# Routed MLP behind linear attention: the first group's queries loaded in 1 KB pieces

## What was changed

The queries of the first group are loaded by head pair, four loads in which one piece is four neighbouring tokens of one head (1 KB), into a place that the weights take later. Partition p then holds tokens 4p to 4p+3; tile t is every fourth token. VectorE copies tiles 0 and 2 and ScalarE tiles 1 and 3 out of it, once all four loads are in. The turned and normalised tiles are written to every fourth column, so that the group's columns are in order again, and the halves of the first product read and write two columns of every four. On TensorE the three query turns 1 to 3 come ahead of the fourth key-value run.

```diff
--- before.py
+++ after.py
@@ -108,6 +108,9 @@
 
 
 
+        with nc.sbuf_tensor("q_raw", [P, 2 * 4 * KC * F], F32) as over_weights:
+            pass
+        q_raw = over_weights[:, 8 * KC * F - TILES * D:8 * KC * F]
         weights = [sb(f"weights{n}", [P, 4 * KC * F], F32R) for n in range(2)]
         w_in_sb = weights[0][:, :].rearrange("p (c s k f) -> p c s k f", c=CH, s=2, k=KC)
         w_out_sb = weights[1][:, :].rearrange("p (c s d) -> p c s d", c=CH, s=2)
@@ -346,6 +349,7 @@
 
 
         passed = sem("passed")
+        q_by_dve, q_by_act = sem("q_by_dve"), sem("q_by_act")
 
 
         OWN = 2 * CH
@@ -437,12 +441,18 @@
                 eng.dma_start(to[low:high, :, 0:steps, :].rearrange("p h j d -> p h (j d)"),
                               rows.rearrange("b h (p j) d -> p (b h) (j d)", p=SP)).then_inc(signal, 16)
 
-        def fetch_q(eng, a, t, q_to, signal):
-            for batch, lo, hi in q_parts(a, t):
-                first_row = a.c * GROUP + t * P + lo - batch * S
-                rows = q[batch:batch + 1, :, first_row:first_row + hi - lo, :]
-                eng.dma_start(q_to[lo:hi, :].rearrange("p (h d) -> p h d", h=H),
-                              rows.rearrange("b h s d -> s (b h) d")).then_inc(signal, 16)
+        def fetch_q_first(eng, hp):
+            rows = q[0:1, PAIR * hp:PAIR * (hp + 1), 0:GROUP, :]
+            eng.dma_start(q_raw[:, hp * D:(hp + 1) * D].rearrange("p (h x) -> p h x", h=PAIR),
+                          rows.rearrange("b h (p j) d -> p (b h) (j d)", j=TILES)).then_inc(first_q_in[hp], 16)
+
+        def q_raw_of(t):
+
+            return q_raw.rearrange("p (h j d) -> p j h d", h=H, j=TILES)[:, t, :, :]
+
+        def of_first_tile(ap, t):
+
+            return ap.rearrange("p k (n j) -> p k n j", j=TILES)[:, :, :, t]
 
         def fetch_q_blocks(eng, a, t, hp, signal):
             for batch, lo, hi in q_parts(a, t):
@@ -845,10 +855,14 @@
                 for part in range(parts):
                     if c == 0:
                         pe.wait_ge(x_lo_done, m.count(TILES, TILES // parts * (part + 1)))
-                    tokens = slice(GROUP // parts * part, GROUP // parts * (part + 1))
+                    tiles = slice(TILES // parts * part, TILES // parts * (part + 1))
+                    h_to, x_from = ps_h[c % 2], x
+                    if parts > 1:
+                        h_to = ps_h[c % 2].rearrange("p (n j) -> p n j", j=TILES)[:, :, tiles]
+                        x_from = [x[s][:, :, :].rearrange("p k (n j) -> p k n j", j=TILES)[:, :, :, tiles] for s in range(2)]
                     for k_ in range(KC):
-                        last = product3(ps_h[c % 2][:, tokens], [w_in_sb[:, c, s, k_, :] for s in range(2)],
-                                        [x[s][:, k_, tokens] for s in range(2)], k_ == 0, k_ == KC - 1)
+                        last = product3(h_to, [w_in_sb[:, c, s, k_, :] for s in range(2)],
+                                        [x_from[s][:, k_] for s in range(2)], k_ == 0, k_ == KC - 1)
                 last.then_inc(h_ps, 1)
 
             def second_product(m, c):
@@ -961,18 +975,22 @@
                 last.then_inc(signal, 1)
 
 
-            for hp in range(2):
-                pe.wait_ge(kv_in[hp], 32)
+            def multiply_first_kv(hp):
+                pe.wait_ge(kv_in[hp] if hp < 2 else first_kv_in[hp - 2], 32)
                 multiply_kv(hp, k_first[hp], v_first[hp])
+
+            def transpose_first_q(t):
+                pe.wait_ge(q_by_act if t % 2 else q_by_dve, t // 2 + 1)
+                transpose_tile(ps_qT_first[t], q_first[t], qT_ps)
+
+            multiply_first_kv(0)
+            multiply_first_kv(1)
             pe.wait_ge(made, 5)
-            pe.wait_ge(first_q_in[0], 16)
-            transpose_tile(ps_qT_first[0], q_first[0], qT_ps)
-            for hp in range(2, HP):
-                pe.wait_ge(first_kv_in[hp - 2], 32)
-                multiply_kv(hp, k_first[hp], v_first[hp])
+            transpose_first_q(0)
+            multiply_first_kv(2)
             for t in range(1, TILES):
-                pe.wait_ge(first_q_in[t], 16)
-                transpose_tile(ps_qT_first[t], q_first[t], qT_ps)
+                transpose_first_q(t)
+            multiply_first_kv(3)
             pe.wait_ge(kv_done, 1)
             for t in range(TILES):
                 pe.wait_ge(qT_done, t + 1)
@@ -1183,10 +1201,14 @@
 
 
             first = Group(0)
-            for t in range(TILES):
-                fetch_q(act, first, t, q_first[t], first_q_in[t])
+            for hp in range(HP):
+                fetch_q_first(act, hp)
             for n in range(2):
                 fetch_own_piece(act, n)
+            for hp in range(HP):
+                act.wait_ge(first_q_in[hp], 16)
+            for t in (1, 3):
+                act.activation(heads_of(q_first[t]), q_raw_of(t), ACT.Copy).then_inc(q_by_act, 1)
             for t in range(TILES):
                 act.wait_ge(qT_ps, t + 1)
                 act.activation(qT_first[t], chunks(ps_qT_first[t][:, :]), ACT.Copy).then_inc(qT_done, 1)
@@ -1198,7 +1220,7 @@
             act.wait_ge(const_in, 48)
             for t in range(TILES):
                 act.wait_ge(xT_ps, t + 1)
-                act.activation(xT[0][0][:, :, t * P:(t + 1) * P], chunks(ps_xT_first[t][:, :]), ACT.Copy,
+                act.activation(of_first_tile(xT[0][0][:, :, :], t), chunks(ps_xT_first[t][:, :]), ACT.Copy,
                                scale=g_col[:, 0:1]).then_inc(x_hi_done, 1)
             for n in range(4, SPLIT_AHEAD):
                 split_own_piece(n)
@@ -1488,6 +1510,10 @@
                     dve.wait_ge(entries_done, r.count(1, 1))
                 assert step == end, (what, step)
 
+            for hp in range(HP):
+                dve.wait_ge(first_q_in[hp], 16)
+            for t in (0, 2):
+                dve.tensor_copy(heads_of(q_first[t]), q_raw_of(t)).then_inc(q_by_dve, 1)
             dve.wait_ge(made, MADE)
 
             dve.wait_ge(kv_ps, HP)
@@ -1501,7 +1527,7 @@
             dve.wait_ge(const_in, 48)
             for t in range(TILES):
                 dve.wait_ge(x_hi_done, t + 1)
-                hi, lo = (x[:, :, t * P:(t + 1) * P] for x in xT[0])
+                hi, lo = (of_first_tile(x[:, :, :], t) for x in xT[0])
                 dve.scalar_tensor_tensor(lo, chunks(ps_xT_first[t][:, :]), g_col[:, 0:1], hi.bitcast(F32), ALU.mult,
                                          ALU.subtract).then_inc(x_lo_done, 1)
 
```

## The program it belongs to

```python
def _attn_ref(q, k, v, g_norm):                       # q, k, v: 8 batches, 8 heads, 576 tokens, 64
    kv = np.einsum('bhsd,bhse->bhde', k, v)
    out = np.einsum('bhsd,bhde->bhse', q, kv)
    rms = np.sqrt(np.mean(out * out, axis=-1, keepdims=True) + 1e-06)
    return (out / rms * g_norm).astype(np.float32)

def _moe_ref(x, w_in, w_out):                         # x: 4608 x 512, d_ff 2048
    g = np.maximum(x @ w_in, 0.0) ** 2
    return g @ w_out

def _moe2_ref(x, modality_id, w_gate, modality_bias, w1, w2):   # 8 experts of 512 x 1024 x 512
    logits = x @ w_gate + modality_bias[modality_id]
    e_idx = np.argmax(logits, axis=1)
    probs = softmax(logits)
    gate_w = probs[np.arange(N), e_idx]
    for e in range(E):
        mask = e_idx == e
        out[mask] = gate_w[mask, None] * (np.maximum(x[mask] @ w1[e], 0.0) @ w2[e])
    return out
```

## Where the time went without the edit

| | before |
| --- | --- |
| time, median of 3 runs | 1372.0 us (1371.12 to 1374.06) |
| profiled execution's own span | 1369.3 us |
| TensorE (PE) busy | 1340.1 us, 98% of the span |
| VectorE (DVE) busy | 832.7 us, 61% |
| ScalarE (ACT) busy | 551.0 us, 40% |
| GpSimd (POOL) busy | 502.8 us, 37% |

### One profiled run, no edit

How to read it: one execution, slowest core, us unless ns; L and a number is a source line. 1 busy time by engine, 2 the same in 40 slices (tenths; PEclk the granted TensorE clock), 3 DMA queues, 4 the chain that set the end, 5 groups by cost and what they waited for, 6 DMA issues and landing times. The chain is left out here.

```text
span 1369.3 us, 21186 instructions
## 1 busy us (share of the span) xinstructions
PE 1340.1 (98%) x6823; PEld 1099.9 (80%) x6823; DVE 832.7 (61%) x1795; ACT 551.0 (40%) x1097; POOL 502.8 (37%) x589
## 2 busy tenths in 40 slices
PE   5999999999999999999999999999999999999997
PEld 5887887887888888878887887877788888888886
DVE  3476574574573674664665755556666666666665
ACT  3443334334233233333333333334455454455543
POOL 2643232222132232132232234504555555555551
PEclk9999999999999999999999999999999999999999
DMA  8644636666666566567564565966995113851270
GB/s 233 187 109 150 200 113 206 190 133 205 188 144 202 164 152 212 162 146 213 147 161 150 145 159 173 280 220 170 330 355 205 50 46 132 300 198 48 76 262 21
DMA packets 224809, 237.50 MB, mean 173 GB/s; under 512 B 100142, under 2 KB 143054, under 8 KB 224722
## 3 DMA queue, kind: packets, MB, share of 16 engines
q1 hardware_dynamic: 173042, 210.67, 50.3%
q0 software_dynamic: 9472, 19.96, 4.6%
q10 hardware_dynamic: 42208, 5.79, 2.6%
HBM read 148.07 MB, written 89.30 MB: 173 GB/s over the span
## 5 line engine op out<-in xcount | busy, mean ns | idle before, releaser
L689 POOL TENSOR_TENSOR stage<-stage,stage_hi 128x512 f32<-128x512 f32 x128 | 171.9, 1343 | 534.6 <-ACT stage_hi L1158 534.4
L1515 DVE TENSOR_TENSOR g_sb<-g_sb 128x512 f32<-128x512 f32 x144 | 101.8, 707 | 297.5 <-ACT g_hi L1215 292.8
L1213 ACT ACTIVATE g_sb<-ps_h 128x512 f32<-128x512 f32 x144 | 86.1, 598 | 448.7 <-DVE g_lo L1519 221.8
L834 PE MATMUL ps_h<-xT_hi,weights 128*128 128x512 f32 (+1 forms) x580 | 230.5, 397 | 0.0
L834 PE MATMUL ps_y<-g_hi,weights 128*128 128x512 f32 x576 | 228.0, 396 | 0.0
L836 PE MATMUL ps_h<-xT_hi,weights 128*128 128x512 f32 (+1 forms) x580 | 225.7, 389 | 0.0
L835 PE MATMUL ps_h<-xT_lo,weights 128*128 128x512 f32 (+1 forms) x580 | 225.3, 388 | 0.0
L836 PE MATMUL ps_y<-g_hi,weights 128*128 128x512 f32 x576 | 224.4, 390 | 0.0
L835 PE MATMUL ps_y<-g_lo,weights 128*128 128x512 f32 x576 | 224.3, 389 | 0.0
L1243 ACT ACTIVATE kv_sb<-ps_h 32x256 f32<-32x256 f32 x384 | 143.9, 375 | 120.3 <-PE ps_h L1010 109.4
L1010 PE MATMUL ps_y<-weights,xT_hi 128*128 128x512 f32 x656 | 176.9, 392 | 0.7 <-DVE xT_lo L1695 0.7
(11 more groups left out here) (267 smaller groups left out, 1723.8 us busy)
## 6 DMA issues: line engine op xcount, KB each, us to landing
stage<-in_moe_w SPq DMA_DIRECT2D x128, 256.0 KB
w_hi<-stage_hi SPq DMA_DIRECT2D x128, 256.0 KB
w_lo<-stage SPq DMA_DIRECT2D x128, 256.0 KB
weights<-w_hi SPq DMA_DIRECT2D x32, 1024.0 KB
weights<-w_lo SPq DMA_DIRECT2D x32, 1024.0 KB, 7.3
rows<-y_sb SPq DMA_DIRECT2D x36, 256.0 KB, 8.5
k_sb<-in_k SPq DMA_DIRECT2D x28, 160.0 KB, 3.4
v_sb<-in_v SPq DMA_DIRECT2D x28, 160.0 KB, 3.3
```

Of the source, the lines that this page charges most:

```text
L689: pool.tensor_tensor(stage[n % 2][:, :], stage[n % 2][:, :], stage_hi[n % 2][:, :].bitcast(F32), ALU.subtract).then_inc(split_lo, 1)
L834: pe.matmul(out_ap, lhs[0], rhs[0], start=start, stop=False)
L1213: act.activation(g_sb[:, :], ps_h[c % 2][:, 0:GROUP], ACT.Relu).then_inc(h_read, 1)
L1515: dve.tensor_tensor(g_sb[:, :], g_sb[:, :], g_sb[:, :], ALU.mult).then_inc(g_done, 1)
```

## Expected

TensorE hardly stops from about 32 us, so the first big product's start was taken to move the end equally; -1.4 - 0.6 + 0.3 + 1.2 = -0.5 us gave 1371.5 us, range 1369.3 to 1374.0.

## On the chip

The edit hardly moved the run time (+0.31%).

The change makes the kernel slower: 1377.8 us median of 8 runs (1374.4 to 1380.6) against 1373.0 us (8 runs, 1371.1 to 1376.7) for the kernel before on the same chip, a ratio of 1.0031 with a 95% interval of 1.0017 to 1.0046, which is 2.3 to 6.3 us. On another, less quiet chip 12 runs, against 29 of the kernel before, gave 1.0020 (1.0000 to 1.0040), which is 0 to 5.5 us.

What follows compares the result with a forecast made beforehand.

Steps and rivals of the forecast that it cites:

- Sum: -1.4 - 0.6 + 0.3 + 1.2 = -0.5 us: Front up to the first big product: vanished waits, earlier second key-value run, exposed copy and late hand-over net -0.5 us.
- the waits that go: TensorE ahead of the heads: waits of 0.99 and 0.41 us for transfers vanish, -1.4 us in the sum.
- the earlier second key-value run: TensorE ahead of the heads: this run should come 0.3 to 1 us earlier, -0.6 us in the sum.
- the copies: Every query tile needs all four loads and a copy of about 0.7 us, about 0.3 us of it exposed.
- the bare hand-over: Fourth key-value run stands last; its result passes VectorE's 0.86 us copy before any head, hand-over about 1.2 us.
- the strongest way to slower: First product's strided halves and strided turned-tile writes run slow; half speed gives about 1375.2 us; slower by over 0.2%: 0.11.
- Queries landing early: Query loads: 1024 pieces at an estimated 50 ns cost 3.2 us, not about 6.4; landing near 10 us, not 18.7.
- The wait of 0.99 us for the fourth run's data: TensorE ahead of the heads: waiting for the fourth key-value run's transfer, 0.99 us, was to vanish.
- The 0.41 us: TensorE ahead of the heads: a 0.41 us wait for the last query tile, landed at 18.69, was to vanish.

## Looking back

### Why the prediction was wrong

The prediction was 1371.5 us, half a microsecond faster, range 1369.3 to 1374.0. Measured were 1377.8 us against 1373.0, 0.31% slower (0.17 to 0.46%).

- **The main cause: putting the columns back in order.** The change writes each turned tile to every fourth column and lets the first product's halves read two columns of four. Both run slower. ScalarE's and VectorE's writes of 128x512 elements went from 0.69 and 0.75 us to 1.10 to 1.19 us, which moved the first product from 31.94 to 33.11 us, and its 24 half-width matmuls took 5.62 us instead of 3.68. Together 3.11 us of a kernel in which TensorE is busy for 98% of the span. From the first heads product to the second chunk of the first product it was 16.0 us before, 19.1 in both traces of the kernel after, and 15.2 with the strides taken out again; that kernel took 1.0009 of the time before (0.9995 to 1.0023).
- **The step that failed** is the sum of the terms, "Sum: -1.4 - 0.6 + 0.3 + 1.2 = -0.5 us": it has the waits that go, the earlier second key-value run, the copies and the bare hand-over, but prices the strides at nothing and gives no reason for that. They stood only in the sentence on the strongest way to slower, at a chance of 0.11, and what that sentence describes is what happened. Its price for the matmuls (half speed, 3.7 us) was too high, because of the 3.68 us before some 1.6 us were at the low clock, where the stride costs next to nothing; its price for the writes was missing. Measured, the read cost 1.94 us and the writes 1.17 us.
- **What of the matmul is slow.** Put into the kernel before, the strided read alone made the 24 matmuls take 5.67 us; the strided write alone left them at 3.71. The read of the moving operand is the cause. The Trainium skill's page "SBUF — State Buffer", section "Door 1: The DMA port swizzle", says that accesses to one 16-byte line are at full rate if there are two hits per line. The writes agree: with elements 8 B apart (two hits) 0.73 to 0.75 us, 16 B apart (one hit) 1.10 to 1.19 us. The matmul's read doesn't: two elements in each 16 B line, and the rate is halved.
- **Queries landing early.** "Queries then land near 10 us rather than 18.7": they were all in at 12.5 us. The query queue gave back 1.2 us of DMA time, not 3.2. Each 256 B packet had taken 21 ns and not the 25 that were the mean of the whole queue, and a 1 KB packet took about 58, not the estimated 50. The second key-value run came 0.7 us later (10.90), not 0.3 to 1 us earlier. The fourth run's data landed at 17.6 instead of 15.2 us: ScalarE's queue, free early, issued its two weight pieces at 2.90 and 3.54 instead of 6.35 and 10.58. Moving these behind the queries brought the loads earlier but left the heads at 19.61.
- **The other terms.** The bare copy behind the last key-value run was right (a 1.03 us wait, forecast 1.2). The wait of 0.99 us for the fourth run's data shrank to 0.21 in the row of the weight load. The 0.41 us was a misreading: it is idle time of the weight load, and that tile's matmuls started 1.07 us after those of the tile ahead (17.62, 18.69), where turns without a wait start 0.85 to 0.91 us apart, so only some 0.2 us were there to win. The copy of the queries left TensorE idle for 0.63 us ahead of the first turn, not 0.3.
- **The heads.** In three traces with the loads, copies and order of the change they started at 19.63, 20.49 and 20.75 us; in five traces with those of before at 19.46 to 20.03. On the mean that is a loss of 0.6 us, where 0.5 us of gain were forecast. The 19.63 of the first trace is the lucky end of that spread: TensorE became fast near 17 us in it, near 18.5 in the second and not before 19.7 in the third.
- **What was missed besides:** TensorE works at the low clock until 17 to 20 us, though the windows of the trace show the full one: a turn takes 1.06 to 1.12 us there, as it does from 28 to 32 us, where the windows show 0.50, and 0.60 to 0.66 once TensorE is kept busy. From the first query turn to the heads it thus takes 6.6 to 7.8 us; kept busy from the start it took 4.8. That work is what stands in the way, not the loads. With TensorE kept busy from 1.5 us on and the tokens left in tile order the heads started at 17.83 and the kernel took 0.9962 of before (0.9936 to 0.9987).

What stays open: the measured 0.31% are 4.3 us (2.3 to 6.3), the rows show 3.1 us in one trace and 4.0 in another, so they can account for the whole of it. Whether more of it is due to the change, behind the front, isn't settled: the time from the second chunk to the end varied by up to 10.8 us between traces of kernels whose work there is the same.

### What to carry to other kernels

A load that permutes the data has to be paid where the order is put back; first see whether it has to be put back at all. Here the load of labels, the token numbers and the store of rows could take the permuted order: the kernel with that and no strides had its 512-column matmul 0.2 us behind the kernel before, and no cost beyond that showed in the time (1.0016, 0.9990 to 1.0043). The strided read by the bounding engine halved its rate. And before trading loads against each other, look at how fast the bounding engine ran the same instruction early and late: one and the same key-value run took 1.55 us or 0.92. The kernel that got the 0.92 us from the start had its heads 1.8 us earlier; faster loads alone had given none.

### What the runs showed of the hardware

- TensorE reading two 4 B columns of every four: matmuls of 256 columns start 0.23 us apart instead of 0.12 at the full clock, and also 0.23 us apart (contiguous: 0.215) at the low one. In the second trace of the change the clock was full at 34 to 35 us and low at 36 to 37 us, with the same 0.23 us in either. So the stride hides what the low clock costs: in the first trace the clock came back only at 37 us instead of 33.6, and that cost nothing inside the product (5.62 us for the 24 matmuls, and 5.60 with the strided product put into the kernel before, where it came back at 32.5). The late return followed a wait of 1.15 us just ahead of the product; that this wait is the cause was not shown.
- A strided write into the accumulation banks, two columns of four, cost the matmul nothing (3.71 against 3.68 us).
- Writing 128x512 elements of 4 B: ScalarE 0.69 us contiguous, 0.73 to 0.75 with elements 8 B apart; VectorE 0.75 in either case; 16 B apart both take 1.10 to 1.19 us.
- Two queues loading at once: a 256 B packet took 21 ns and a 1 KB packet 58 ns in the first 13 us, so pieces four times the size took 0.7 of the time for the same bytes.
- The clock at the start. In every kernel that began idle the first three key-value runs took 1.54 or 1.55 us each, and 0.92 us once TensorE had been fed from 1.45 us on; the granted clock shown for both is 1.00. After 4.8 us of idleness behind the heads the clock is low again (0.50 from 28 to 32 us in the kernel before); with the idle time filled there was no low clock until after 900 us.
- How much that start costs depends on when the clock rises. In the run that only moved the order it stayed low through the heads of three tiles (3.62 us for two of them, 1.95 elsewhere), and a delay of 3.0 us at the start of the heads grew to 5.5 us at the second chunk.
